# The four feed-forward products of an attention and feed-forward kernel by Strassen's scheme

### What is the reference?

```python
# q, k, v [4, 8, 576, 64]; M_prev [4, 8, 64, 64]; z_prev [4, 8, 64]; beta [8]
a = softmax(causal(q @ k.T / 8)); local = a @ v
q_p = phi(q)
mem_out = (q_p @ M_prev) / (q_p . z_prev + 1e-06)
x = sigmoid(beta) * mem_out + (1 - sigmoid(beta)) * local   # as [2304, 512]
g = x @ w_gate                    # [2304, 1536]
x = (g * sigmoid(g) * (x @ w_val)) @ w_mid    # [2304, 512]; w_mid is moe_w_out
h = x @ w_in                      # [2304, 2048]
return (h * sigmoid(1.702 * h)) @ w_out       # [2304, 512]
```

### What does the change do?

Each of the four products (x by w_gate and w_val, hidden by w_mid, x by w_in, hidden by w_out) is cut into 2 by 2 blocks and made from seven block products (Winograd's form of Strassen's scheme) in place of eight. Tokens are cut into three chunks of 768, each of two halves of 384. In the first product of either layer, a unit (a pair of hidden tiles, one chunk) is seven products of two k-tiles with 384 moving columns; weights are the outer loop, so each tile is loaded and split once, and the seven factors of all tokens stay on chip. The seven factors of the hidden activations are summed and written to device memory. The second product of either layer goes over the seven block products as its outer loop, makes that product's weight factor, and for each chunk reloads and splits the activations' factor; with w_mid the moving operand is 384 columns, with w_out it is 256. Partial results are added by VectorE. Sums are spread over VectorE and GpSimd, high parts are cast on ScalarE. The buffers get fixed addresses, and attention's loops are reordered only so far as the storage of `x` asks.

```diff
+CP = 3
+HALF = 384
+SPAN = 2 * HALF
+A11, S2, S3, S1, A12, S4, A22 = range(7)
+B11, T2, T3, T1, B21, B22, T4 = range(7)
+STEP_A = (A11, A12, S2, S3, A22, S1, S4)
+STEP_NAMES = ("1", "2", "6", "7", "4", "5", "3")
+SPILL_AT = (0, 1, 4, 5, 2, 3, 6)
+SPILL_AT_H = (0, 1, 4, 5, 6, 3, 2)
+BASE = 16512
...
+        h_spill = nc.dram_tensor("h_spill", [7, CP, P, J1, HALF], F32).ap()
+        g_spill = nc.dram_tensor("g_spill", [7, CP, P, J2, HALF], F32).ap()
...
+            def spill_h(jj, c):
+                slot, jp = jj % 2, jj // 2
+                sp.wait_ge(hid_made, 2 * (unit_no(1, jj, c) + 1))
+                if slot == 0:
+                    sp.dma_start(h_spill[0, c, :, jp, :], h_own[0][:, c, 0]
+                                 ).then_inc(h_spilled[0][c], 16)
+                else:
+                    sp.dma_start(h_spill[1:3, c, :, jp, :].rearrange("k p t -> p k t"),
+                                 h_own[1][:, c]).then_inc(h_spilled[1][c], 16)
...
+            def load_h(s):
+                pi, c = s // CP, s % CP
+                if s < 3:
+                    sp.wait_ge(prod_done, 7 * (UNITS1 - 2))
+                else:
+                    sp.wait_ge(hf_split, s - 2)
+                name = STEP_NAMES[pi]
+                if name == "1":
+                    sp.wait_ge(h_spilled[0][c], 16 * J1)
+                elif name in ("2", "3"):
+                    sp.wait_ge(h_spilled[1][c], 16 * J1)
+                else:
+                    sp.wait_ge(hs_spilled[c], 16 * J1)
+                sp.dma_start(h_raw[s % 3][:], h_spill[SPILL_AT_H[pi], c]).then_inc(hr_loaded[s % 3], 16)
...
+            def product(stage, jj, c, k, dst, fresh):
+                slot = w_no(stage, jj) % 2
+                if jj == 0:
+                    pe.wait_ge(xf_split, xf_no(stage, c, k))
+                for kt in range(2):
+                    col = slice(kt * P, (kt + 1) * P)
+                    last = three(dst, wf_h[slot][:, k, col], wf_l[slot][:, k, col],
+                                 xf_h[stage, c][:, k, kt, :], xf_l[stage, c][:, k, kt, :],
+                                 fresh and kt == 0, kt == 1)
+                last.then_inc(prod_done, 1)
+            def first_unit(stage, jj, c):
+                u = unit_no(stage, jj, c)
+                if c == 0:
+                    pe.wait_ge(w_split, 5 * (w_no(stage, jj) + 1))
+                if u == 0:
+                    pe.wait_ge(p_split, START + PAIRS * T_UNITS)
+                elif u == 1:
+                    pe.wait_ge(phi_split, PAIRS)
+                    pe.wait_ge(x_stored, START + PAIRS)
+                elif stage == 1:
+                    pe.wait_ge(hid_made, 2 * (u - 1))
+                elif u < UNITS1 + 2:
+                    pe.wait_ge(mid_taken, 12 * CP - 1)
+                else:
+                    pe.wait_ge(gelu_done, 4 * (u - 2 - UNITS1) + 2)
+                product(stage, jj, c, 0, unit_at(u, "a"), True)
+                if u >= 2:
+                    pe.wait_ge(t2_made, u - 1)
+                if u == UNITS1:
+                    pe.wait_ge(mid_taken, 12 * CP)
+                product(stage, jj, c, 1, unit_at(u, "b"), True)
+                if u >= 2:
+                    pe.wait_ge(c21_made, u - 1)
+                product(stage, jj, c, 2, unit_at(u, "d"), True)
+                if u >= 2:
+                    pe.wait_ge(c12_made, u - 1)
+                product(stage, jj, c, 3, unit_at(u, "c"), True)
+                pe.wait_ge(p1_read, u + 1)
+                product(stage, jj, c, 4, unit_at(u, "a"), False)
+                pe.wait_ge(c22_made, u + 1)
+                product(stage, jj, c, 5, unit_at(u, "c"), False)
+                pe.wait_ge(t3_made, u + 1)
+                product(stage, jj, c, 6, unit_at(u, "d"), False)
+            def first_stage(stage):
+                for jj in range(tiles(stage)):
+                    for c in range(CP):
+                        first_unit(stage, jj, c)
+            def second_1():
+                for s in range(7 * CP):
+                    pi = s // CP
+                    if s % CP == 0:
+                        pe.wait_ge(wm_split, pi + 1)
+                    pe.wait_ge(hf_split, s + 1)
+                    for i in range(2):
+                        n = 2 * s + i
+                        if n < 8:
+                            pe.wait_ge(hid_made, 2 * (UNITS1 - 1 + n // 4))
+                        elif n < 14:
+                            pe.wait_ge(mid_kept, n - 7)
+                        else:
+                            pe.wait_ge(mid_taken, n - 13)
+                        col = slice(i * P, (i + 1) * P)
+                        for kt in range(J1):
+                            last = three(bank(n % 8), wmf_h[pi % 2][:, kt, col],
+                                         wmf_l[pi % 2][:, kt, col], hf_h[s % 2][:, kt, :],
+                                         hf_l[s % 2][:, kt, :], kt == 0, kt == J1 - 1)
+                        last.then_inc(mid_done, 1)
...
+            def second_2():
+                for s in range(7 * CP):
+                    pi = s // CP
+                    if s % CP == 0:
+                        pe.wait_ge(wo_split, pi + 1)
+                    pe.wait_ge(gf_split, s + 1)
+                    for t in range(3):
+                        n = 3 * s + t
+                        if n < 8:
+                            pe.wait_ge(gelu_done, 4 * (UNITS2 - 1 + n // 4))
+                        elif n < 17:
+                            pe.wait_ge(out_kept, n - 7)
+                        else:
+                            pe.wait_ge(out_taken, n - 16)
                         col = slice(t * P, (t + 1) * P)
-                        last = three(acc[:, t * BANK:t * BANK + DM], h_h[:, col], h_l[:, col],
-                                     w_h[:, slot, 2 * DM:3 * DM], w_l[:, slot, 2 * DM:3 * DM],
-                                     first, last_j)
-                last.then_inc(second_done, 1)
-
-            def chunk(stage, c, after):
-
-
-                if width(c) == S0:
-                    operand = xs_operands(c)
-                else:
-                    operand = chunk_input(stage, c)
-                for j in range(tiles(stage)):
-                    if j + 1 < tiles(stage):
-                        first_product(stage, c, j + 1, operand)
-                    elif after:
-                        first_product(*after, 0)
-                    if j == 0:
-                        pe.wait_ge(x_stored, START + PAIRS)
-                        pe.wait_ge(acc_read, START + chunk_no(stage, c))
-                    second_product(stage, c, j)
+                        for kt in range(J2):
+                            last = three(psum[:, (n % 8) * BANK:(n % 8) * BANK + 2 * P],
+                                         gf_h[s % 2][:, kt, col], gf_l[s % 2][:, kt, col],
+                                         wof_h[pi % 2][:, kt, :], wof_l[pi % 2][:, kt, :],
+                                         kt == 0, kt == J2 - 1)
+                        last.then_inc(out_done, 1)
...
+            def lo_x(stage, c, k):
+                if stage == 1 and c == 0 and k == 0:
+                    dve.wait_ge(q_tr, PAIRS)
+                    dve.wait_ge(k_tr, PAIRS)
+                    dve.wait_ge(p_tr, (PAIRS - 1) * T_UNITS)
+                dve.wait_ge(xf_hi, xf_no(stage, c, k))
+                nc.vector.tensor_tensor(xf_l[stage, c][:, k], xf_raw(stage, c, k),
+                                        xf_h[stage, c][:, k], ALU.subtract).then_inc(xf_split, 1)
+            def sum_x(stage, c):
+                done = 4 * (stage - 1)
+                dve.wait_ge(mid_taken, X2_DONE[c])
+                dve.wait_ge(wm_split, 7)
+                dve.wait_ge(mid_done, 36)
+                b11, b12 = x_block(c, 0, 0), x_block(c, 0, 1)
+                b21, b22 = x_block(c, 1, 0), x_block(c, 1, 1)
+                t1, t2 = xf_raw(stage, c, T1), xf_raw(stage, c, T2)
+                nc.vector.tensor_tensor(t1, b12, b11, ALU.subtract).then_inc(xf_summed[c], 1)
+                nc.vector.tensor_tensor(xf_raw(stage, c, T3), b22, b12, ALU.subtract
+                                        ).then_inc(xf_summed[c], 1)
+                dve.wait_ge(xf_summed[c], done + 1)
+                nc.vector.tensor_tensor(t2, b22, t1, ALU.subtract).then_inc(xf_summed[c], 1)
+                dve.wait_ge(xf_summed[c], done + 3)
+                nc.vector.tensor_tensor(xf_raw(stage, c, T4), b21, t2, ALU.subtract
+                                        ).then_inc(xf_summed[c], 1)
...
+            def add_t2(stage, u, held):
+                dve.wait_ge(p1_read, u + 1)
+                dve.wait_ge(prod_done, 7 * u + 2)
+                nc.vector.tensor_tensor(held, unit_at(u, "b"), held, ALU.add).then_inc(t2_made, 1)
+            def add_t3(u, held, dst):
+                dve.wait_ge(t2_made, u + 1)
+                dve.wait_ge(prod_done, 7 * u + 3)
```

(151 more changed lines are left out.)

1081 lines of the change are left out of this document (742 added, 339 removed).

### What does the profiler show before the change?

The page is one execution under the profiler, slowest core; times in us unless marked ns, Lnnn a source line. Parts: engine busy times, 40 slices in busy tenths (PEclk is TensorE's granted clock), DMA queues, the critical chain, the costliest instruction groups (busy, mean ns, idle before and its releaser), DMA issues.

```text
span 1152.1 us, 18040 instructions
## 1 busy us (share of the span) xinstructions
PE 1109.2 (96%) x5872; PEld 927.4 (80%) x5872; DVE 648.2 (56%) x1317; ACT 496.9 (43%) x912; POOL 575.7 (50%) x381
## 2 busy tenths in 40 slices
PE   5999999999799999999999998999989999999987
PEld 3888888887688888888888888988878888888876
DVE  6999999996464246236325635453354344333355
ACT  4777877786322232223233333333333243233343
POOL 4666656666344444444343437644344444444464
PEclk8999999999899999999999999999999999999999
DMA  5222222233323233333323234432232342242252
GB/s 121 66 52 49 59 64 54 48 92 84 109 85 108 83 109 95 96 99 92 106 85 110 83 110 138 128 110 92 91 127 91 99 138 91 93 144 92 92 171 67
DMA packets 188677, 110.11 MB, mean 96 GB/s; under 512 B 65888, under 2 KB 168288, under 8 KB 188512
## 3 DMA queue, kind: packets, MB, share of 16 engines
q1 hardware_dynamic: 186528, 105.42, 31.4%
q10 hardware_dynamic: 2112, 4.19, 1.0%
HBM read 104.86 MB, written 4.72 MB: 95 GB/s over the span
## 4 chain that ended last, share of the span: by engine, by line
PE 84%; ACT 5%; issue 4%; DVE 4%; SPq 1%; ACTq 0%; DVEq 0%; DMA 0%; POOL 0%; POOLq 0%
PE psum L424 27%; PE psum L425 26%; PE psum L426 26%; ACT prob L977 3%; PE psum L399 2%; PE psum L487 2%; PE psum L459 2%; DVE hid_l L893 1%; DVE hid_h L890 1%; ACT pT_h L953 1%; ACT qlast_h L939 1%; DVE prob L769 0%; ACT y L1079 0%; SPq L311 0%; DVE pT_l L760 0%
## 5 line engine op out<-in xcount | busy, mean ns | idle before, releaser
L1219 POOL TENSOR_TENSOR w_s<-w_stage,w_s 128x1024 fp32r<-128x1024 f32 (+1 forms) x140 | 403.6, 2884 | 460.3 <-ACT w_s L1037 460.3
L1037 ACT CAST w_s<-w_stage 128x1024 fp32r<-128x1024 f32 (+1 forms) x140 | 172.8, 1235 | 271.9 <-PE psum L426 267.1
L424 PE MATMUL psum<-xs,w_s 128*128 (+1 forms) x640 | 249.3, 389 | 0.3 <-issue 0.3
L425 PE MATMUL psum<-xs,w_s 128*128 (+1 forms) x640 | 249.1, 389 | 0.0
L426 PE MATMUL psum<-xs,w_s 128*128 (+1 forms) x640 | 249.1, 389 | 0.0
L1059 ACT ACTIVATE sig<-psum 128x512 f32<-128x512 f32 (+1 forms) x140 | 77.7, 555 | 281.4 <-PE psum L426 281.4
L886 DVE TENSOR_TENSOR hid<-psum,sig 128x512 f32<-128x512 f32 (+1 forms) x80 | 50.8, 635 | 192.8 <-ACT sig L1059 192.8
L880 DVE TENSOR_TENSOR gated<-psum,sig 128x512 f32<-128x512 f32 (+1 forms) x60 | 38.2, 637 | 206.1 <-ACT sig L1059 206.1
L424 PEld LDWEIGHTS psum<-xs,w_s 128*128 128x128 f32 x640 | 120.2, 188 | 25.3 <-issue 0.5
L426 PEld LDWEIGHTS psum<-xs,w_s 128*128 128x128 f32 x640 | 120.2, 188 | 25.1
L425 PEld LDWEIGHTS psum<-xs,w_s 128*128 128x128 f32 x640 | 120.1, 188 | 24.7
(11 more groups left out here) (110 smaller groups left out, 1869.5 us busy)
## 6 DMA issues: line engine op xcount, KB each, us to landing
w_stage<-in_moe_w_out_dram SPq DMA_DIRECT2D x140, 256.0 KB, 3.0
w_stage<-in_moe_w_in_dram SPq DMA_DIRECT2D x80, 256.0 KB, 2.7
w_stage<-in_moe_w_gate_dram SPq DMA_DIRECT2D x60, 256.0 KB, 3.0
w_stage<-in_moe_w_val_dram SPq DMA_DIRECT2D x60, 256.0 KB, 3.4
q_in<-in_q_dram SPq DMA_DIRECT2D x32, 128.0 KB, 2.4
k_in<-in_k_dram SPq DMA_DIRECT2D x32, 128.0 KB, 2.5
v_in<-in_v_dram SPq DMA_DIRECT2D x32, 128.0 KB, 2.4
out_dram<-y ACTq DMA_DIRECT2D x4, 1024.0 KB, 4.3
```

Of the source, the lines that this page charges most:

```text
L424: nc.tensor.matmul(dst, ah, bh, start=start, stop=False, skip_group_check=True)
L425: nc.tensor.matmul(dst, ah, bl, start=False, stop=False, skip_group_check=True)
L1037: nc.scalar.copy(w_h[:, slot, a:b], w_stage[slot][:, a:b]).then_inc(w_hi, 1)
L1219: nc.gpsimd.tensor_tensor(w_l[:, slot, a:b], w_stage[slot][:, a:b], w_h[:, slot, a:b], ALU.subtract).then_inc(w_split, 1)
```

### How fast was the old version?

| | us |
|---|---|
| time, median of 3 runs (1154.28 to 1157.28) | 1156.05 |
| span of the profiled execution | 1152.1 |
| PE busy | 1109.2 (96%) |
| weight loads busy | 927.4 (80%) |
| VectorE busy | 648.2 (56%) |
| ScalarE busy | 496.9 (43%) |
| GpSimd busy | 575.7 (50%) |
| DMA, mean over the span | 96 GB/s |

### What happened to the run time?

The kernel now needs 3.1% more time.

The changed kernel takes 1192.1 us (median of 4, 1191.1 to 1193.3) against 1156.7 us of the kernel before: a ratio of 1.0314, with a 95% interval of 1.0299 to 1.0329. It is 3.1% slower. The profiled execution has a span of 1191.5 us, 39.4 us above that of before.

A forecast was written before the change was run, and what follows sets the result against it. TensorE was taken to bound the feed-forward part. 283.5 us to attention's last matmuls, 731 us of feed-forward matmuls and 50 us of stalls sum to 1,064 us, range 1,040 to 1,105 us, with chance 0.93 of faster.

The forecast's parts named there:

- The removal: Feed-forward matmuls: columns fall from 1,880,064 to 1,645,056 (seven eighths), from 833 us to 731 us, 102 us less.
- In steady state they fit: Feed-forward part: added VectorE and GpSimd work fits beside TensorE, some 4 us of VectorE against 7.1 us per first-product unit.
- The two starts: Where chunks 1 and 2 are factored behind unit 0: stalls of 12 us at each of the two starts.
- The feared rival: VectorE's and GpSimd's subtractions exclude each other, reloads late: 42 steps stretch by half, 150 us more, some 1,200 us; slower 0.05.
- Reloads: Second products: stalls of 8 us into and in each of the two product-outermost stages.
- the tail: End of the kernel: 5 us of stalls.
- Attention's end: Around the end of attention, its last matmuls at about 283.5 us: stalls of 5 us.

### Why was the prediction wrong?

Forecast was 1,064 us, measured 1192.1 us, and the sign was wrong. The main cause: TensorE waits for work that stands in the wrong place of another engine's in-order queue, and after most such waits it runs at half clock (1.2 in place of 2.4 GHz) for some microseconds. Moving GpSimd's sums and splits of the next weights ahead of its sums of the last results, with no work removed, took the time from 1192.1 to 1164.5 us; with the factors of the second and third chunk of tokens made only 16 columns wide and the reloads freed from waiting for the spills as well it was 1124.6 us, against some 1156.5 us for the kernel before. Of the 127 us between the forecast and the measured span, 19 us are matmul time, 12 us attention's end, and 96 us idle time and slow clock in the feed-forward part (141 us there, where 45 us had been given).

- **The removal was right in kind, 19 us too large.** Seven block products in place of eight were to save 102 us of matmul time, from 0.170 and 0.115 us for 384 and 256 columns. They took 0.174 and 0.119 us where nothing stalled, so the saving is 833 - 750 = 83 us.
- **"In steady state they fit" was the step that failed.** This was said of the added sums and splits on the other engines, and it compared durations: some 4 us of VectorE for 7.1 us of TensorE in a unit. The sums did fit. In the first product of layer 2 GpSimd was busy for 127 of 246 us, yet TensorE waited 2.4 to 2.9 us for the weights at each of the last six tiles, because GpSimd first waited (3.55 us in the timeline) for a sum that VectorE makes only in the middle of the next unit. A forecast of 183 us for that stage (1008 matmuls at 0.170 us and a start of 12 us) met 245.9 us, of which 52.6 idle. What had to be read was the order of each engine's queue and what the head of it waits for.
- **The two starts were under-priced.** 12 us were given for the start of each layer, where the second and third chunk of tokens are factored. VectorE did five to seven subtractions of 768 columns ahead of additions that TensorE waited for, and while GpSimd made its sums each took some 2.5 us and not 0.95: one wait alone was 10.2 us. With this factoring cut to 16 columns the time fell by 25.9 us, though the edit itself slowed TensorE by an estimated 13 us.
- **The half clock had no term.** The mean granted clock fell from 0.989 to 0.951, from 25 to 117 us at half clock, and in the feed-forward part this cost 28 us more than before on top of the idle time. That it is a cost of its own is shown: useless matmuls in eight waits, 144 in all, made the kernel 11.7 us faster, 7.6 us of it in the first product of layer 2, and raised the mean clock to 0.963. The Trainium skill, TensorE: Matmul & The Clock Gate, section "HAM oscillation — how this bites in real kernels", describes this pattern, where a wait at every tile starts the next tile at the low clock, and prices it at half of the throttled time. By that rule, as an estimate, 92 us more at half clock would cost 46 us. The trace agrees once idle time is taken out: some 28 us of the 92 lay in waits of TensorE, and half of the other 64 us is 32 us over the whole kernel, beside the 28 us above. It differs in that the low clock came behind four of the six waits of 2.4 to 2.9 us, not behind each.
- **The feared rival was real, but stood elsewhere.** The prediction's way to a slower kernel was that VectorE and GpSimd exclude each other in the second products, with late reloads: 150 us, some 1,200 us in all (1,064 + 150 is 1,214). That the measured time lies near it is chance. The two do slow each other: with GpSimd's work in the second products cut to 16 columns a tile, VectorE's longest subtractions fell from 5.8 and 6.7 us to 3.1 and 4.2 us. The time fell by only 14.9 us, part of that by GpSimd's shorter chain of sums; the 150 us did not come from there. It counted more at the starts of the layers, where the prediction had not put it: four subtractions of 768 columns at the start of layer 2 took 9.7 us beside GpSimd's sums and 3.7 us when those sums were cut to 16 columns, which is 6 us of the 10.2 us wait there. The Trainium skill, SBUF — State Buffer, section "SBUF: two separate sides", calls the port pair that the two engines share an exclusive lock held for a whole instruction; the subtraction that grows from 0.95 to 2.55 us beside GpSimd's sums agrees.
- **Reloads** were given 8 us a layer, together with all else that stalls the second products. Loads that wait for no spill gained 10.7 us, which is about right; but these two stages had 32 us idle in all, the tail included, where 16 us for them and 5 us for the tail had been given. The largest single wait there, 8.5 us in the w_mid stage, follows in the timeline from a late load of the second half of w_mid (ScalarE idle for 6.76 us) and from a subtraction that took some 5 us beside GpSimd's sums. It stayed at 8.0 us with the reloads freed and fell to 6.1 us with GpSimd's work cut; the late load was not changed by a run.
- **Attention's end** was given 5 us. It came 16.6 us later (300.1 and 283.5 us, some 0.8 us of that being six matmuls which before stand behind the first hidden tile): GpSimd's first weights and sums of `x` stand between its work for the last pairs, and TensorE waited twice, 11.1 us, for the split of v. One of these splits began at 242.6 us in the kernel before and at 249.0 us in the changed one, behind 6.4 us of such sums. No run changed this place; the two waits are in every run of the changed kernel, and the cause is read from the timelines only.

### What carries over to other kernels?

When a change hands more side work to engines that look half idle, go through each queue instruction by instruction and ask what the head of it waits for: work that nothing blocks belongs ahead of work that waits for the unit in flight. Price a new wait of TensorE at its length plus the slow stretch behind it, and count waits, not only microseconds. An algorithm that saves an eighth of the matmuls saved 83 us here, so 77 us of new idle time in the feed-forward part, in pieces of 1 to 10 us, with 28 us of slow clock behind them and 16.6 us at attention's end, were enough to turn it into a loss.

### What did the runs show of the hardware?

- Short waits cost clock as well: in the four stretches of 40 us from 800 to 960 us, where TensorE's idle time is six waits of 2.4 to 2.9 us at the tiles of w_in and one of 4.2 us, the granted clock was 0.96, 0.92, 0.99 and 0.91 of full speed. Of the five that stand alone, each of 2.9 us, four were followed by a half-clock stretch, and the one at 902.75 us was not. Over the whole w_in stage it was 0.90, and 0.94 with the waits filled by matmuls whose result nobody reads.
- New weights for each matmul of 256 moving columns cost little: 0.119 us each, where the rate per column of the 512-column matmuls (0.443 ns) gives 0.113 us, though a weight load shows as 0.196 us and the loads are busy for 185.8 of 203.3 us in w_out.
- Reading 16 columns 24 times over as the moving operand, in place of 384 in a row, made a mix of matmuls of which two thirds did so 3% slower (778 and 801 in 140 us).
- VectorE's subtractions and GpSimd's sums slow each other: at the start of w_in a 768-column subtraction of VectorE took 0.95 us alone and 2.55 us beside GpSimd's 768-column sums, and such a sum 1.83 us alone and 2.52 us beside it.
